# Products nobody reads in TensorE's gaps, and a third buffer for probabilities, in the first attention chunk

**Profile.** How to read it: one execution, slowest core, us unless ns; L and a number is a source line. 1 busy time by engine, 2 the same in 40 slices (tenths; PEclk the granted TensorE clock), 3 DMA queues, 4 the chain that set the end, 5 groups by cost and what they waited for, 6 DMA issues and landing times.

```text
span 818.4 us, 13142 instructions
## 1 busy us (share of the span) xinstructions
PE 783.1 (96%) x4432; PEld 661.0 (81%) x4433; DVE 523.2 (64%) x1090; ACT 393.7 (48%) x946; POOL 263.7 (32%) x197
## 2 busy tenths in 40 slices
PE   5799999999999999999999999978999999999995
PEld 4688888888888888888888989756888888888883
DVE  5766665567656755676557345585786777777752
ACT  5588766655666666556655656622312113113000
POOL 5366411113111321122112336650325055155100
PEclk9999999999999999999999999998999999999998
DMA  9941111112111111112100303146573546644110
GB/s 332 352 126 36 36 36 36 36 36 76 37 36 36 60 51 36 36 33 78 32 5 1 142 1 103 65 142 244 171 221 121 169 146 199 193 142 140 52 39 26
DMA packets 33778, 79.06 MB, mean 97 GB/s; under 512 B 3936, under 2 KB 4736, under 8 KB 33728
## 3 DMA queue, kind: packets, MB, share of 16 engines
q1 hardware_dynamic: 17152, 34.22, 13.6%
q10 hardware_dynamic: 13456, 33.92, 12.5%
q0 software_dynamic: 3120, 10.26, 3.2%
HBM read 65.75 MB, written 12.64 MB: 96 GB/s over the span
## 4 chain that ended last, share of the span: by engine, by line
PE 92%; DVE 4%; ACT 1%; DMA 1%; issue 1%; SPq 0%; POOL 0%; DVEq 0%; POOLq 0%
PE acc L441 25%; PE ps_h L426 24%; PE ps_h L565 14%; PE acc L589 14%; PE ps_s L391 4%; PE misc L410 2%; PE acc L578 2%; PE ps_s L403 2%; DVE u_sb L1095 1%; PE misc L538 1%; DMA x_row<-dispatched_x 1%; PE misc L452 1%; PE acc L410 1%; PE acc L403 1%; PE misc L468 0%
## 5 line engine op out<-in xcount | busy, mean ns | idle before, releaser
L1155 POOL TENSOR_TENSOR g_lo<-u_sb,g_hi 128x384 fp32r<-128x384 f32 x96 | 97.2, 1013 | 327.3 <-DVE g_hi L875 327.2
L426 PE MATMUL ps_h<-xT_hi,w_hi 128*128 128x384 f32 x384 | 134.1, 349 | 1.2 <-DVE xT_lo L858 1.2
L426 PE MATMUL ps_h<-xT_hi,w_lo 128*128 128x384 f32 x384 | 130.3, 339 | 0.0
L426 PE MATMUL ps_h<-xT_lo,w_hi 128*128 128x384 f32 x384 | 130.3, 339 | 0.0
L713 ACT ACTIVATE u_sb<-u_sb 128x384 f32<-128x384 f32 x96 | 50.3, 524 | 161.5 <-DVE u_sb L864 161.5
L441 PE MATMUL acc<-w_hi,g_hi 128*128 128x512 f32 x288 | 121.0, 420 | 1.1 <-POOL g_lo L1155 1.1
L441 PE MATMUL acc<-w_hi,g_lo 128*128 128x512 f32 x288 | 113.5, 394 | 0.0
L864 DVE TENSOR_SCALAR u_sb<-ps_h 128x384 f32<-128x384 f32 x96 | 53.5, 558 | 93.9 <-PE ps_h L426 92.2
L441 PE MATMUL acc<-w_lo,g_hi 128*128 128x512 f32 x288 | 113.5, 394 | 0.0
L658 ACT ACTIVATE w_hi<-stage 128x1024 f32 (+1 forms) x32 | 31.9, 1049 | 113.2 <-issue 106.7
L1163 POOL TENSOR_TENSOR w_lo<-stage,w_hi 128x1024 f32 (+1 forms) x32 | 75.7, 2393 | 27.3 <-ACT w_hi L658 19.8
(11 more groups left out here) (163 smaller groups left out, 1464.9 us busy)
## 6 DMA issues: line engine op xcount, KB each, us to landing
stage<-in_w ACTq DMA_DIRECT2D x36, 512.0 KB, 5.2
stage<-in_pack SPq DMA_DIRECT2D x43, 352.0 KB, 3.0
stage_w<-in_w ACTq DMA_DIRECT2D x28, 512.0 KB, 4.2
x_row<-dispatched_x SPq DMA_DIRECT2D x22, 258.0 KB, 2.7
w_loaded<-in_w_in SPq DMA_DIRECT2D x8, 512.0 KB, 8.0
w_loaded<-in_w_out SPq DMA_DIRECT2D x8, 512.0 KB, 8.6
dispatched_x<-x2T SPq DMA_DIRECT2D x9, 258.0 KB, 5.7
w_loaded<-in_pack SPq DMA_DIRECT2D x4, 352.0 KB, 8.1
```

The lines of the kernel that those rows point to most:

```text
L426: mm = pe.matmul(ps_h[f % 2][:, 0:CHUNK], w[:, o:o + P], x[:, c % 2, k, :], start=(k == 0 and w is w_hi and x is xT_hi), stop=(k == KD - 1 ...
L1155: nc.gpsimd.tensor_tensor(g_lo[:, n % RING, :], u_sb[:, n % RING, :], g_hi[:, n % RING, :].bitcast(F32), ALU.subtract).then_inc(g_lo_done, 1)
```

**Starting point.**

| What | Before |
|---|---|
| Time, median of 3 runs | 820.58 us (818.92 to 822.98) |
| Time of the profiled execution | 820.29 us |
| Its span | 818.4 us |
| PE busy | 783.1 us (96%) |
| DVE, ACT, POOL busy | 523.2, 393.7, 263.7 us |
| PE in the chain that ended last | 92% |
| PE busy in 15 to 35 us | 15.99 of 20 us |
| DVE busy in 15 to 35 us | 16.15 of 20 us |
| First product of the MLP starts | 37.34 us |

**Task.**

```python
scores = scale * np.matmul(q, k.transpose(0, 1, 3, 2))          # B, H, S, D = 4, 8, 576, 64
scores = np.where(masks[None], scores, -1000000000.0)           # window 32; half of the heads with dilation 4
attn = softmax(scores)                                          # max taken off, sum + 1e-09
x = (attn @ v) as (2304, 512)
h = x @ w_in                                                    # 512 -> 2048
x = (h * np.tanh(log1p(exp(h)))) @ w_out                        # 2048 -> 512
e_idx = np.argmax(x @ w_gate, axis=1)                           # 8 experts
out[mask] = gate_w[mask] * eom[mask] * (np.maximum(x[mask] @ w1[e], 0.0) @ w2[e])
```

**Patch.**

- TensorE runs products of `g_hi` with itself (128x128 by 128x384, `fp32r`) into PSUM banks that hold nothing at that time: 10 in front of the first scores, 4 behind each of the first two scores, 2 in front of each of the eight turnings, 4 behind each, and 6 in front of the first MLP product. GpSimd sets that part of `g_hi` to 1.0 at its start, and TensorE waits for that. Nothing reads the products.
- The probabilities of the first chunk use three buffers in turn (`probs` and two pieces of `u_sb`) instead of two; masking of group G then waits for the turning of group G-3, not G-2.
- The first group's load is issued as two halves of 64 partitions, one by SyncE and one by ScalarE.

```diff
@@ -150,7 +150,8 @@
         pad_rows = x2T[:, 0:2, :].rearrange("p r n -> p (r n)")[:, 0:ROW]
         cmp18 = u_sb[0:1, :, :].rearrange("p r n -> p (r n)")[:, 0:NE * (N // P)].rearrange("p (e k) -> p e k", e=NE)
 
-        early_probs = u_sb[0:QP, :, :].rearrange("p r n -> p (r n)")[:, 0:HG * P].rearrange("p (h k) -> p h k", h=HG)
+        early_probs = [u_sb[0:QP, :, :].rearrange("p r n -> p (r n)")[:, i * HG * P:(i + 1) * HG * P].rearrange("p (h k) -> p h k", h=HG)
+                       for i in range(2)]
 
         phase2 = ExitStack()
         xe_hi0 = sb("xe_hi0", [P, D], F32R, phase2)
@@ -269,7 +272,7 @@
             return ring[:, G % AHEAD, :]
 
         def probs_place(G):
-            return early_probs if G < NG and G % 2 else probs[:, :, :]
+            return early_probs[G % 3 - 1] if G < NG and G % 3 else probs[:, :, :]
 
         def exp_place(G):
 
@@ -309,7 +312,7 @@
             def load_mask(m):
                 sp.dma_start(mask_sb[:, m, :], masks[m]).then_inc(mask_in[m], 16)
 
-            load_group(0)
+            sp.dma_start(qkv[0:DH, 0, 0:PACK], pack[0:DH, :]).then_inc(first_in, 16)
             load_mask(FIRST)
             load_group(2)
             load_mask(INNER)
@@ -379,10 +382,15 @@
         def _(pe):
             def scores(G):
                 qk = group_place(qkv, w_loaded, G)
-                if AHEAD <= G < NG:
+                if G == 0:
+                    pe.wait_ge(first_in, 32)
+                elif AHEAD <= G < NG:
                     pe.wait_ge(early_in[G - AHEAD], 16)
+                elif G < AHEAD:
+                    pe.wait_ge(qkv_in[G], 16)
                 else:
-                    pe.wait_ge(qkv_in[G % AHEAD], 16 if G < AHEAD else 16 * (G // AHEAD))
+
+                    pe.wait_ge(qkv_in[G % AHEAD], 16 * (G // AHEAD - (1 if G % AHEAD == 0 else 0)))
                 if G > 0:
                     pe.wait_ge(masked, G)
                 for pair in range(HG // 2):
@@ -538,8 +546,17 @@
                     mm = pe.transpose(misc[:, k * P:(k + 1) * P], x_row[:, k * P:(k + 1) * P], ident[:, :])
                 mm.then_inc(tx_done, 1)
 
+            def keep_busy(bank, count):
+
+                for _ in range(count):
+                    pe.matmul(bank[:, 0:CHUNK], g_hi[:, 0, 0:P], g_hi[:, 0, :], start=True, stop=True)
+
+            pe.wait_ge(filled, 1)
+            keep_busy(misc, 10)
             scores(0)
+            keep_busy(misc, 4)
             scores(1)
+            keep_busy(misc, 4)
             pe.wait_ge(ident_in, 16)
             for G in range(NG + 1):
                 if G > 0:
@@ -549,7 +566,10 @@
                 if G + 2 <= NG:
                     scores(G + 2)
                 if G < NG:
+                    keep_busy(misc, 2)
                     turn_probs(G)
+                    keep_busy(misc if G < NG - 1 else ps_h[0], 4)
+            keep_busy(ps_h[0], 6)
             pe.wait_ge(consts_in, 16 * 4)
             for c in range(NCHUNK):
                 round_(c)
@@ -769,6 +789,7 @@
                             act.wait_ge(h_ready, last * NF + 3 * QUARTER)
                             first_w2_hi(W2_HI_AT[st])
 
+            act.dma_start(qkv[DH:P, 0, 0:PACK], pack[DH:P, :]).then_inc(first_in, 16)
             act.dma_start(qkv[:, 1, 0:PACK], pack[P:2 * P, :]).then_inc(qkv_in[1], 16)
             nc.scalar.preload_act_table_set("natural_log_exp_and_others")
             act.wait_ge(half_set, 1)
@@ -818,8 +839,8 @@
             def mask_scores(G):
                 dve.wait_ge(scores_ready, G + 1)
                 m = mask_of(G)
-                if 2 <= G <= NG:
-                    dve.wait_ge(probsT_full, G - 1)
+                if 3 <= G <= NG:
+                    dve.wait_ge(probsT_full, G - 2 if G < NG else G - 1)
                 nc.vector.scalar_tensor_tensor(out=probs_place(G).rearrange("q (o j) k -> q o (j k)", o=2),
                                                in0=ps_s[0:QP, :, 0:T_OFF], scalar=SCALE,
                                                in1=mask_sb[:, m:m + 1, :].to_broadcast([QP, 2, HG // 2 * P]),
@@ -1189,6 +1210,7 @@
                     if c == last and st in W2_LO_AT:
                         first_w2_lo(W2_LO_AT[st])
 
+            nc.gpsimd.memset(g_hi[:, 0, :].bitcast(F32), 1.0).then_inc(filled, 1)
             for i in range(W_EARLY):
                 split_early(i)
             for c in range(NCHUNK):
```

More of the change, by code:

```diff
@@ L185, in build @@
         zeroed = sem("zeroed")
+        filled = sem("filled")
         padded = sem("padded")
@@ L191, in build @@
         qkv_in = [sem(f"qkv_in{i}") for i in range(AHEAD)]
+        first_in = sem("first_in")
         early_in = [sem(f"early_in{i}") for i in range(NG - AHEAD)]
```

**Effect.** The edit saved 0.79% of the run time.

The changed kernel took 814.19 us (median of 11 runs, 812.43 to 818.6), the kernel before 820.58 us beside it (11 runs, 818.05 to 822.98). The ratio is 0.9921, 95% interval 0.9903 to 0.9939: 6.4 us faster. The profiled execution has a span of 812.9 us (818.4 before).

The account below looks back on a forecast made before the run. The prediction took TensorE at its low clock to bound the first 38 us, then VectorE. Sum: 820.6 - 4.7 (stage) - 1.7 (behind it) = 814.2 us; predicted 814, range 810 to 818.5.

Parts of the forecast that it names:

- The clock rises at the start instead of at the MLP: First attention chunk: TensorE's clock rises near 6 us instead of 42.7, as added products fill the load wait and gaps.
- The small work shrinks, and the cycle goes to VectorE's 2.87 us: First chunk's cycles: TensorE's 3.52 us falls to about 2.6, VectorE then sets the pace; some 2.5 us saved.
- The third buffer saves about 1 us once, at the third masking: First chunk: third masking, which waited for the first turning, starts about 1 us sooner.
- A faster start of 0.4 us: Start of the first chunk: 0.4 us saved, part of the stage's 4.7 us.
- The end of the stage gives 0.8 us: End of the stage before the first large product: the drained end gives about 0.8 us.
- Behind the stage 2.4 us, of which ScalarE's chain gives back 0.7: First MLP products, a turning and small ones at high clock: 2.4 us gained, about 0.7 lost before the next turning.
- Later work only moves: After that: work is bound by TensorE and only moves forward, with no further gain or loss.
- The way to slower: First chunk: gaps keep the clock low, fillers cost 10 us less 1, about 829 us; slower by over 0.5% given 0.08.

**Why the prediction was right.**

The main cause is TensorE's clock in the first attention chunk. With the products that nobody reads as the only addition to the kernel before, the time went from 820.58 to 815.34 us; with everything but these products it was 822.27. A cycle is the time from one group's value products to the next group's. At the low clock of 1.2 GHz the first chunk's small matmuls set a cycle of 3.52 us, at the high clock of 2.4 GHz it is 2.73 us. Below, the MLP's end is the start of the product in the last MLP step that waits for GpSimd to make the low part of g, the gated values; it came at 519.97 us instead of 526.41, and at 521.25 with these products as the only addition, so they give 5.16 of the 6.44 us. I forecast 814 us and 814.19 was measured. The mechanism was right; that the number is as close as this is partly luck, since one term was wrong in sign and others made up for it. Term by term:

- **The clock rises at the start instead of at the MLP.** Forecast for 6 us, measured near 7: the first scores took 1.17 us at 4.73, the second, the same work, 0.68 at 7.54. Before, 384-column products still ran 0.32 us apart at 42.3 us. The Trainium skill, "TensorE: Matmul & The Clock Gate", Part 1 on the HAM clock gate, says that the throttled level is the default and that activity releases it; the traces agree, with 0.32 and 0.17 us between the same products.
- **The small work shrinks, and the cycle goes to VectorE's 2.87 us.** Right in kind. TensorE's cycle is 2.73 us where I said about 2.6: the small work takes 1.37 of it (said 1.5) and the six added products with the copy's wait 1.36 (said 1.0). VectorE's round is 2.77 where I said 2.87, since the end of one round overlaps the start of the next by 0.1, and 3.07 in the strided groups where I said 3.15. The two engines are within 0.05 us of each other. Four cycles of masking, from the fourth to the eighth group, took 11.38 us instead of 13.99: 2.6 us saved, forecast 2.5.
- **The third buffer saves about 1 us once, at the third masking.** The third masking starts at 10.47 us, against 11.29 before and 11.18 in the changed kernel with two buffers, so the buffer gives 0.7 us there. But taken away from the whole change it costs 1.7 us at the MLP's end (521.67 instead of 519.97), because VectorE then waits for a turning in later rounds too. The sum left out that part. And without the products the third buffer has nothing to give in the cycle: 3.52 us, as before.
- **A faster start of 0.4 us.** This was the term that failed; the prediction gave no row for it. The first turning came 0.32 us later (10.61 instead of 10.29). Half of that is the halved first load: it puts another issue in front of the second group's load in ScalarE's queue, and that load took 6.1 us to land instead of 4.0. With the load in one piece the first turning came at 10.45 us, and the first MLP product at 32.46 instead of 32.73. The other half comes with the ten products in front, which end after the first load has landed: the first scores start at 4.73 us instead of 4.58, in one piece or two. By the fourth masking the kernel was 1.35 us ahead, against the 1.4 forecast for start and buffer together: the clock, which was up from 7 us on, and which those two terms did not count, hid the shortfall. That is luck.
- **The end of the stage gives 0.8 us.** Measured 0.65: from the eighth masking to the first MLP product 7.97 us instead of 8.62. The stage as a whole is 4.61 us shorter (1.35 + 2.61 + 0.65), forecast 4.7.
- **Behind the stage 2.4 us, of which ScalarE's chain gives back 0.7.** Measured 2.44 up to the first product of the second matrix (8.12 us after the first MLP product, 10.56 before), and 0.60 given back: TensorE waits 1.43 us for the next probabilities instead of 0.83. Sum forecast 1.7, measured 1.84.
- **Later work only moves.** The MLP's end came 6.44 us sooner, the median 6.39. That these agree to 0.05 us is chance: in the two traces what lies behind the MLP's end took 292.0 us before and 292.9 after.
- **The way to slower: gaps keep the clock low and the products cost 10 us.** Refuted. With the products around the turnings and before the MLP alone, TensorE was hardly idle even at the low clock, the clock rose near 16 us and the MLP's end came 3.5 us sooner than before the change. The danger was real on the other side. With the 18 products in front alone, the clock rose near 5 us, was down again by 9, up from 12 to 18 and half from 19 us on, and the time was 821.81 us, no gain at all.

**What to carry to other kernels.**

Where a stage of small matmuls with short gaps is bound by TensorE itself, compare how far apart equal instructions run there and in a dense stage. A factor near 1.85 (0.32 against 0.17 us here) is the clock, and products nobody reads, placed where the engine waits anyway, can buy it back at little cost. Here they had to stand in every cycle, since without them the clock fell back; those in front only brought the rise forward. Look afterwards for the next bound: here VectorE's wait for a buffer became worth 1.7 us only when the clock was up, and splitting a load whose wait is already filled only delayed the load behind it. Judge a change of this size by a place in the trace close behind it as well as by the median: here the work far behind it varied by some 3 us from kernel to kernel.

**What the runs showed that I had not expected.**

- The clock fell with no long pause. With the products in front alone it was granted in full from 12 to 18 us; from 15 to 18 us TensorE was busy 1.72 of 3 us with small matmuls, its longest gap before the fall was 1.03 us, and from 19 us on the clock was half. The Trainium skill, "TensorE: Matmul & The Clock Gate", section "Why this matters for your kernels", tells readers to avoid idle gaps much longer than that, since one such gap brings the clock back down. Keeping to it would not have been enough here: many short gaps did it, as filling them kept the clock up.
- The profile's column for the granted clock reads 1.00 for the first 37 us of the kernel before, where equal products ran at half pace. In the kernel with the products in front alone it did show the half clock, 0.57 from 8 to 11 us and 0.50 from 19 to 37, but only after the clock had been up once. So in a first stage the length of instructions is the evidence, not that column.
- The clock did not rise at the same time behind the same products. With the products in front alone it rose inside the first scores (0.80 us at 4.74), in the other four kernels with these products only behind them (1.17 us at 4.73 or 4.74), and in the one with the load in one piece as late as 7 us (four products in 1.58 us at 5.84, the next scores in 0.68 at 7.35). So tenths of a microsecond at the start of one trace are not the work of the edit alone.
- The halved load delayed the second group's load by different amounts: the second scores started at 7.54 and 7.46 us in the two kernels with all products and halved load, and at 8.31 to 8.49 in the three with fewer products. One of these three, the one with the products in front alone, has the same TensorE instructions up to there, so the number of products that have run is not the reason. The cause is open.
- After 520 us, the same work at the same place took 27.4, 28.95 or 30.5 us by how much of it ran at the low clock. That moves a single execution by as much as half of what this change gained, and the work behind that place differed by another 3.1 us between traces.
